# Keys of four units transposed by VectorE and small transfers instead of TensorE, and outputs and states on ScalarE

## The edit

For units 6 to 9 (`TURNED`) TensorE's transposes and ScalarE's copy of `pkt` are dropped. VectorE transposes `k_in` within blocks of 32 by 32 into `rkp`, and SyncE moves the 16 blocks of each unit (32 rows by 4 groups by 32 elements) to their places in `k_tok` with 16 transfers. From unit 6 on ScalarE instead of VectorE copies the outputs from `puy` to `y3` and `X` and multiplies the state by the decay (`carry`), and VectorE keeps the addition to the state.

```diff
+        TURNED = range(BY_TOKEN, NU - N)
...
+            def shuffle_keys(un):
+                n, j = TURNED.index(un), states(un)
+                sp.wait_ge(turn_done, n + 1)
+                sp.wait_ge(u_mm, j - 1)
+                for i in range(4):
+                    for t in range(4):
+                        rows_, steps_ = slice(32 * i, 32 * (i + 1)), slice(32 * t, 32 * (t + 1))
+                        sp.dma_start(k_tok[steps_, j % 2, :, rows_], blocks(rkp[rows_, un % 2])[:, :, steps_]).then_inc(
+                            ktok_in[n], 16)
...
                 if a + 2 < NU:
                     load_unit(a + 2)
                     load_v(a + 2)
+                if turned(b):
+                    shuffle_keys(b)
                 give_output(a)
                 give_output(b)
                 choose(s + 1)
+                if turned(a + 2):
+                    shuffle_keys(a + 2)
                 if s == 0:
                     given(sp, 1)
                 if b + 2 < NU:
                     load_unit(b + 2)
                     load_v(b + 2)
...
             def keys_by_step(un):
-                if not carried(un):
+                if not carried(un) or turned(un):
                     return
...
-                pe.wait_ge(ktok_done, states(un + 1))
+                if turned(un):
+                    pe.wait_ge(ktok_in[TURNED.index(un)], 16 * 16)
+                else:
+                    pe.wait_ge(ktok_done, states(un + 1))
...
+            def output(un):      # ScalarE
+                s, b, _ = place(un)
+                act.wait_ge(y_mm, un + 1)
+                act.copy(y3[:, un % 2], last_bank(un)).then_inc(y_done, 1)
+                act.copy(X[:, s % 2, :, b, 1:C + 1], blocks(y_bank(un))[:, 0:KT]).then_inc(main_done, 1)
...
                     key_high(s, 0)
+                    output(a)
                     flag_out(s + 1)
                     key_high(s, 1)
                     keys(b)
-                    for n in range(2, KG):
-                        key_high(s, n)
+                    key_high(s, 2)
+                    if carried(a):
+                        carry(a)
+                    key_high(s, 3)
+                    output(b)
                     mix(s + 1)
+                    if carried(b):
+                        carry(b)
...
+            def turn(un):        # VectorE
+                if not turned(un):
+                    return
+                dve.wait_ge(kin_done, un + 1)
+                dve.wait_ge(c_mm, BY_TOKEN - 2 + un % 2 + 1)
+                if turned(un - 2):
+                    dve.wait_ge(ktok_in[TURNED.index(un - 2)], 16 * 16)
+                dve.transpose(rkp[:, un % 2], k_in[:, un % 2]).then_inc(turn_done, 1)
...
             # VectorE, stage 1: turn(a + 2) after add_on(b), turn(b + 2) after scan(b + 2)
             # VectorE, stages 2 to 4: output and carry of a and b dropped, add_on(a) after mask(b),
             # add_on(b) after mask(a + 2), turn(a + 2) after own_weights(a + 2), turn(b + 2) after scan(b + 2)
```

More of the change, by code:

```diff
@@ L345, in build @@
             "bonus_done", "ktok_done", "att_done", "main_done", "y_done"))
+        turn_done, ktok_in = sem("turn_done"), [sem(f"ktok_in{i}") for i in range(NU - N - BY_TOKEN)]
         z_done, state_done, x_in, total_done = sem("z_done"), sem("state_done"), sem("x_in"), sem("total_done")
@@ L421, in build, with turned, by_tensor @@
         BY_SCALAR = [(N * s + 1, 1) for s in (1, 2)]
+        TURNED = range(BY_TOKEN, NU - N)
+        def turned(un):
+            return un in TURNED
+        def by_tensor(n):
+            return min(n, BY_TOKEN)
         def late(un):
@@ L958, in flag_of @@
                 elif s:
-                    pe.wait_ge(ktok_done, states(N * s + 1))
+                    pe.wait_ge(ktok_done, by_tensor(states(N * s + 1)))
+                    pe.wait_ge(flag_done, s)
                 pe.matmul(flag_place(s, N * (s + 1)), ones[:], outside[:, 0:N * (s + 1)],
@@ L1288, in _ @@
             pe.wait_ge(state_done, states(NU))
-            pe.wait_ge(ktok_done, states(NU))
+            pe.wait_ge(ktok_done, by_tensor(states(NU)))
             pe.wait_ge(bonus_done, BY_TOKEN)
@@ L1752, in scan_back @@
                     dve.wait_ge(sc_mm, un - 1)
-                    dve.wait_ge(kt_mm, states(un - 1))
+                    dve.wait_ge(kt_mm, by_tensor(states(un - 1)))
+                    if turned(un - 2):
+                        dve.wait_ge(turn_done, TURNED.index(un - 2) + 1)
                 dve.tensor_tensor(blocks(k_in[:, un % 2]), blocks(inw[:, un % 3, W1 + WIDE:W1 + 2 * WIDE]),
@@ L1763, in queries @@
                                   ALU.mult).then_inc(rin_done, 1)
+            def turn(un):
[3 more added lines that the diff above has]
+                dve.wait_ge(c_mm, BY_TOKEN - 2 + un % 2 + 1)
+                if turned(un - 2):
+                    dve.wait_ge(ktok_in[TURNED.index(un - 2)], 16 * 16)
+                dve.transpose(rkp[:, un % 2], k_in[:, un % 2]).then_inc(turn_done, 1)
             def mask(un):
@@ L1814, in add_on @@
                 dve.wait_ge(u_mm, n + 1)
+                if un >= BY_TOKEN:
+                    dve.wait_ge(main_done, un + 1)
                 dve.wait_ge(state_done, n - N + 1)
@@ L1833, in carry @@
                                   ALU.mult).then_inc(state_done, 1)
[L1835 to L1839, removed]
             def last_output(un):
[L1843 to L1846, removed]
                 dve.wait_ge(bonus_done, un + 1)
@@ L1866, in main_output @@
                                           ALU.add).then_inc(main_done if kt == KT - 1 else first_done, 1)
-                    return
-                if un >= BY_TOKEN:
-                    dve.tensor_copy(X[:, s % 2, :, b, 1:C + 1], blocks(y_bank(un))[:, 0:KT]).then_inc(main_done, 1)
                     return
@@ L2017, in _ @@
                     add_on(b)
+                    turn(a + 2)
                     own_weights(a + 2)
@@ L2025, in _ @@
                     scan(b + 2)
+                    turn(b + 2)
                 elif s < STAGES - 1:
@@ L2028, in _ @@
                         scan_on(a + 2)
-                    output(a)
-                    carry_on(a)
                     own_weights(b)
@@ L2033, in _ @@
                     mask(b)
+                    if carried(a):
+                        add_on(a)
                     if a + 2 < NU:
@@ L2037, in _ @@
                         own_weights(a + 2)
-                    output(b)
-                    carry_on(b)
+                    turn(a + 2)
                     if a + 2 < NU:
@@ L2042, in _ @@
                         mask(a + 2)
+                    if carried(b):
+                        add_on(b)
                     step_before(s + 1)
```

## What the kernel has to compute

```python
for t in range(S):                       # attention, D = 48
    cur = einsum('bhd,bhe->bhde', u * k[t], v[t])
    y[t] = einsum('bhd,bhde->bhe', r[t], state + cur)
    state = w[t][..., None] * state + einsum('bhd,bhe->bhde', k[t], v[t])
...
k = relu(xk @ w_k); v = k*k @ w_v; r = sigmoid(xr @ w_r); x = r * v   # xk, xr: mixes of a step and the one before
...
h = gelu(x @ w_in); u, v = halves of h; gated = u * (w_sg @ norm(v) * g_ln + b_sg); y = x + gated @ w_out
```

## The kernel as it stood

| | |
|---|---|
| time, median of 3 (lowest, highest) | 303.06 us (302.86, 303.98) |
| profiled execution: time, span | 302.18 us, 300.5 us |
| TensorE busy | 295.3 us (98%) |
| VectorE busy | 245.0 us (82%) |
| ScalarE busy | 165.9 us (55%) |
| chain that ended last, shares | TensorE 92%, VectorE 4%, ScalarE 1% |
| `X<-y` transfers, issue to landing, median | 1.9 us |
| granted clock of TensorE, 80 to 180 us | 1.00 |

### Profiler output for the unedited kernel

How to read it: one execution, slowest core, us unless ns; L and a number is a source line. 1 busy time by engine, 2 the same in 40 slices (tenths; PEclk the granted TensorE clock), 3 DMA queues, 4 the chain that set the end, 5 groups by cost and what they waited for, 6 DMA issues and landing times.

```text
span 300.5 us, 7446 instructions
## 1 busy us (share of the span) xinstructions
PE 295.3 (98%) x2872; PEld 278.0 (93%) x2872; DVE 245.0 (82%) x416; ACT 165.9 (55%) x342; POOL 100.5 (33%) x90
## 2 busy tenths in 40 slices
PE   7999999999999999999999999999999999999996
PEld 3689899999999999999999998889999999999995
DVE  5989999997899898987465999999995889986222
ACT  7379887844778367467758996323783423212000
POOL 7450250047057206802510732645000335444000
PEclk9999999999999999999999999999999999999999
DMA  7999208200920560060059106100000035200222
GB/s 242 396 410 395 88 17 317 89 9 9 343 85 7 174 258 9 5 215 2 9 157 379 51 3 272 44 0 0 1 2 1 0 107 196 120 0 26 107 90 94
DMA packets 12794, 35.54 MB, mean 118 GB/s; under 512 B 1296, under 2 KB 7632, under 8 KB 11216
## 3 DMA queue, kind: packets, MB, share of 16 engines
q1 hardware_dynamic: 12336, 34.56, 30.8%
q10 hardware_dynamic: 416, 0.45, 0.5%
HBM read 29.79 MB, written 4.72 MB: 115 GB/s over the span
## 4 chain that ended last, share of the span: by engine, by line
PE 92%; DVE 4%; issue 1%; ACT 1%; DVEq 0%; ACTq 0%
PE dense L1074 35%; PE dense L467 5%; PE dense L466 5%; PE dense L465 5%; PE ps L466 3%; PE ps L465 3%; PE ps L467 3%; PE dense L1158 3%; PE dense L461 3%; PE puy L466 3%; PE puy L467 3%; PE puy L465 3%; PE ps L913 2%; PE puy L1023 2%; PE puy L999 2%; PE pkt L465 2%
## 5 line engine op out<-in xcount | busy, mean ns | idle before, releaser
L821 POOL TENSOR_TENSOR k_l<-sq,k_h 128x512 fp32r<-128x512 f32 x22 | 32.6, 1493 | 28.9 <-ACT sq L1488 26.3
L1074 PE MATMUL dense<-xkr_h,wk_h 128*128 128x256 f32 x144 | 38.5, 289 | 0.0
L1074 PE MATMUL dense<-xkr_h,wk_l 128*128 128x256 f32 x144 | 36.0, 283 | 0.0
L866 POOL TENSOR_TENSOR gated_l<-gu,gated_h 128x384 fp32r<-128x384 f32 x16 | 20.0, 1260 | 46.5 <-ACT gated_h L1617 46.5
L1074 PE MATMUL dense<-k_h,wv_h 128*128 128x256 f32 x120 | 31.8, 291 | 0.0
L1074 PE MATMUL dense<-k_h,wv_l 128*128 128x256 f32 x120 | 30.8, 282 | 0.0
L1074 PE MATMUL dense<-xkr_l,wk_h 128*128 128x256 f32 x144 | 30.3, 283 | 0.0
L1074 PEld LDWEIGHTS dense<-xkr_h,wk_h 128*128 128x128 f32 x144 | 27.5, 191 | 0.3
L1617 ACT CAST gated_h<-gu 128x384 fp32r<-128x384 f32 x16 | 8.2, 514 | 33.5 <-DVE gu L2110 33.5
L1074 PEld LDWEIGHTS dense<-xkr_h,wk_l 128*128 128x128 f32 x144 | 26.7, 192 | 0.0
L1436 ACT ACTIVATE xf<-X,par 128x256 f32<-128x256 f32 x36 | 17.5, 504 | 15.5 <-DMA X<-y 14.6
(11 more groups left out here) (291 smaller groups left out, 924.5 us busy)
## 6 DMA issues: line engine op xcount, KB each, us to landing
inw<-in_units SPq DMA_DIRECT2D x6, 1154.5 KB, 6.9
vb<-in_vT SPq DMA_DIRECT2D x12, 384.0 KB, 8.4
inw<-in_units SPq DMA_DIRECT2D x4, 1026.5 KB, 9.8
x_aside<-x SPq DMA_DIRECT2D x1, 2304.0 KB, 6.9
x<-x_aside SPq DMA_DIRECT2D x1, 2304.0 KB, 8.6
out_y<-y_out SPq DMA_DIRECT2D x12, 192.0 KB, 1.9
wsg_rawA<-in_wsgT SPq DMA_DIRECT2D x3, 576.0 KB, 6.7
wk_raw<-in_moe_w_k SPq DMA_DIRECT2D x3, 512.0 KB, 10.3
```

Of the source, the lines that this page charges most:

```text
L821: pool.tensor_tensor(k2_l[:, 2 * n:2 * n + 2], sq[:, j % 2].rearrange("p (g t) -> p g t", g=2), k2_h[:, 2 * n:2 * n + 2], ALU.subtract).th ...
L866: pool.tensor_tensor(gated_l[b, x][:, cols], gu[b, x][:, cols], gated_h[b, x][:, cols], ALU.subtract).then_inc(gl_done, 1)
L1074: return pe.matmul(pm[bk][:, n * T:(n + 1) * T], weight[:, t, cols], inputs[:, t], start=first, stop=last, skip_group_check=True)
```

## On the chip

Run time went up by 7.4%.

The changed kernel took 325.1 us (median; 324.29 to 326.35) against 302.96 us of the kernel before in the same comparison: a ratio of 1.074, 95% interval 1.072 to 1.076, 22.1 us more. The profiled execution took 325.16 us, its span is 323.4 us.

The account below looks back on a forecast made before the run. TensorE was taken to bound the kernel where the change acts. Its added waits, summing to 23.4 us, were taken as 20, less 1.8 for the dropped transposes: 18 us more, 321 us, range 309 to 331.

Parts of the forecast that it names:

- scores of unit 7: TensorE waits up to 8.8 us, as unit 6's 16 transfers are issued ahead of the load of unit 7.
- state of unit 7: TensorE waits 3.8 us: unit 7's turn and transfers need 12.5 us, TensorE gets there after 8.7.
- scores of unit 9: TensorE waits 7 us, as unit 8's transfers precede the load of unit 9, with some 2 us more slack.
- state of unit 9: TensorE waits 3.8 us for unit 9's own turn and transfers, reckoned as for unit 7.
- The price of an issue: On SyncE's queue each small transfer takes 0.62 us, like the outputs of y; 16 make 9.9 us per unit.
- The step that was off: Waits summing to 23.4 us taken as 20: loads may land sooner, and savings in one wait shorten the next.
- The gain: Four transposes of each of units 6 to 9 leave TensorE, 0.44 us per unit, 1.8 us gained in full.
- The way to the other side: 128-byte-row transfers issue in about 0.1 us, no wait appears: 301.3 us; faster by over 0.5% had chance 0.08.

## Looking back

### Why the prediction was right, and what was off in it

**The cause.** The prediction said that the 16 small transfers per unit, issued one after the other on SyncE's queue, would hold up the loads behind them and then TensorE. That is what happened. The changed kernel issues 64 of them at 0.64 us each and takes 325.1 us; with 4 per unit, moving the same bytes in runs of the same 128 bytes, it took 302.9 us, the time of before. That kernel leaves out the exchange between groups of 32 rows, but in the changed kernel the transfers that stay in their rows are issued no faster than the others, 0.60 us as well. With the loads put ahead of the 16 transfers it took 313.25 us, so the late loads are some 12 of the 22 us. Most of the rest is moved blocks that land late (waits of 6.6 us there), and a load still held up behind the transfers (1.2 us); the remainder isn't broken down. The other half of the change, outputs and states on ScalarE, took 302.6 us alone: no part in it.

**The terms.** The prediction added up four waits of TensorE: at the scores of units 7 and 9, whose loads come late, and at the states of the same units, whose moved blocks come late. Each can be checked by how much later TensorE's work starts at that point than in the kernel before, beyond what it was late at the point above. The 0.44 us of a unit's transposes, which TensorE no longer does, are added, since without them TensorE is ready, and begins to wait, that much earlier.

| point on TensorE | forecast | start before | start after | later than at the point above |
|---|---|---|---|---|
| scores of unit 7 | 8.8 | 86.56 | 94.90 | 8.34 + 0.44 = 8.8 |
| state of unit 7 | 3.8 | 95.71 | 107.95 | 3.90 + 0.44 = 4.3 |
| scores of unit 9 | 7 | 113.80 | 132.37 | 6.33 + 0.44 = 6.8 |
| state of unit 9 | 3.8 | 122.95 | 145.12 | 3.60 + 0.44 = 4.0 |

Forecast 23.4 us, measured 23.9; less 4 times 0.44 for the transposes, 22.1 us, the measured loss. The price of an issue was taken from the nearest transfers in the trace of before (0.62 us; measured 0.64), and a load took 5.3 us instead of 5.9 to land, which about offset each other. One wait was not named: unit 6's own blocks landed late too, and TensorE waited 1.95 us for them at 86.59. It adds nothing, since the scores of unit 7 come right behind and had to wait for the load anyway.

**The step that was off** is the last one: the sum of 23.4 us was cut to 20, because a load might land sooner and because what is saved in one wait would shorten the next. The loads did land 0.6 us sooner, but the dearer issues took that back, and the waits didn't shorten each other. Between 75 and 145 us the chain that ended last is a relay: transfers, load, VectorE's scan and its transpose within blocks, transfers again, each begun when the one before it ends. TensorE has 1.1 us of it, at 107.95, between the landing of unit 7's blocks and the transfers of unit 8. Delays on such a relay add up in full. Uncut, the forecast would have been 303.06 + 23.4 - 1.8 = 324.7 us, and 325.1 was measured; the 321 us given was 4 us low, within its range.

**Waits are not the delay.** Added up, TensorE's waits in the changed kernel are only 12.0 us for scaled keys and 5.9 for moved blocks, 17.9 us, not 23.9. The rest is matmuls that ran slower behind the waits: TensorE's busy time rose from 295.3 to 299.9 us though it had 16 transposes fewer. That slowness cost little by itself: behind each slow stretch TensorE had to wait for the relay again (2.1 us before 107.95, 5.2 before 132.37, 1.8 before 145.12), and behind the last wait the granted clock is 1.00. It turned idle time into busy time. Whoever sizes the loss by summing waits would be 6 us short here.

**The gain.** The transposes were put at 1.8 us. With every added wait taken away (four transfers, loads ahead) the kernel was 1.55 us faster than before. The mechanism and nearly the size were right; in the changed kernel it was buried under 24 us of delay.

**The way to the other side**, that transfers of 128-byte runs might be issued in 0.1 us or so, would have given 301.3 us. It was out by a factor of six in the issue time. The time it gives is that of a kernel without the added waits, and the one with four transfers and the loads first reached 301.1 us.

### What to carry to other kernels

Count the transfers that a change adds to an in-order queue, multiply by the issue time of the nearest transfer in the trace, and ask what stands behind them in that queue: here the load for a later unit, with some 2 us of slack, which 16 transfers of 16 KB delayed by 10 us. Four times the bytes and runs in one transfer hardly entered (0.64 us against 0.60); the number of transfers did. Issuing the loads first gave back half of the loss. Where a delay runs through a relay of loads and preparation that restarts at each unit, add its terms without a discount, and read it at fixed points of the bound engine rather than from its summed waits.

### What the runs showed of the hardware

A long wait was followed by slower matmuls. TensorE in the changed kernel, by stretches (length, busy, instructions, granted clock, DMA share, GB/s):

```profile
84.00:88.00 4.00, 2.05 (x54) 1.00 0.46 102
88.00:92.00 4.00, 0.09 (x6) 0.65 1.00 414
92.00:94.90 2.90, 0.00 (x0) 0.50 0.96 395
94.90:98.00 3.10, 3.10 (x54) 0.50 0.10 21
98.00:100.00 2.00, 2.00 (x13) 0.64 0.18 28
100.00:102.00 2.00, 2.00 (x19) 1.00 0.20 35
```

TensorE did nothing for 6.8 us, and the granted clock fell from 1.00 to 0.50 (1.2 of 2.4 GHz); the scores that followed took 1.56 us instead of the 0.90 of the same group before the waits, and the clock was back at 1.00 by 100 us. The Trainium skill ("TensorE: Matmul & The Clock Gate", part 1) calls the slow level the default, from which work on the engine releases it; these rows agree. In this kernel the slow stretch lay beside the relay and hardly added to the time: TensorE came to unit 7's state early enough to wait another 2.1 us for the moved blocks.

VectorE turned the keys of a unit, 128x512 elements of four bytes, in 0.70 us, as quick as a multiplication of that size (0.69 us). That is not yet the transpose of the whole; the exchange of blocks between groups of 32 rows is missing. The Trainium skill says so of VectorE's transpose ("VectorE: DVE Perf Modes", section "The three transpose paths"): blocks of 32 by 32, each turned by itself. Here VectorE's part cost 0.70 us a unit and the exchange 10.4 us of a queue, against 0.44 us of TensorE and a copy of 0.58 us on ScalarE for the whole.
